# Regrouped probability chunks and reordered expert tables, weight transfers and splits in an attention, feed-forward and expert kernel

**Profile.** The page is one execution under the profiler, slowest core; times in us unless marked ns, Lnnn a source line. Parts: engine busy times, 40 slices in busy tenths (PEclk is TensorE's granted clock), DMA queues, the critical chain, the costliest instruction groups (busy, mean ns, idle before and its releaser), DMA issues.

```text
span 584.8 us, 12127 instructions
## 1 busy us (share of the span) xinstructions
PE 567.0 (97%) x3545; PEld 480.7 (82%) x3545; DVE 408.6 (70%) x1115; ACT 246.4 (42%) x626; POOL 234.1 (40%) x278
## 2 busy tenths in 40 slices
PE   8999999999999999999999999999999998999994
PEld 6667676766779999998998999899899976777772
DVE  5887878878761123784787388388549887499993
ACT  4676767667661121122122122122211451578671
POOL 4778677776852110130222022023113332244444
PEclk9999999999999999999999999999999999999998
DMA  6334435354305001002001100200101630799910
GB/s 172 103 121 127 136 106 145 99 137 125 108 28 174 1 37 72 2 1 109 2 1 39 69 0 0 108 0 0 72 37 31 258 127 5 275 415 416 401 57 19
DMA packets 32620, 60.39 MB, mean 103 GB/s; under 512 B 13821, under 2 KB 20093, under 8 KB 29392
## 3 DMA queue, kind: packets, MB, share of 16 engines
q1 hardware_dynamic: 30320, 57.51, 28.7%
q0 software_dynamic: 1856, 2.44, 1.3%
q10 hardware_dynamic: 416, 0.10, 0.1%
HBM read 50.36 MB, written 11.45 MB: 106 GB/s over the span
## 4 chain that ended last, share of the span: by engine, by line
PE 77%; ACT 7%; DVE 5%; issue 5%; DMA 2%; SPq 1%; DVEq 1%; POOL 1%; ACTq 1%; POOLq 0%
PE psS L1542 39%; PE psO L1425 8%; PE psT L1587 8%; PE psT L1446 7%; ACT prob L800 4%; PE psS L1587 4%; PE psS L1392 4%; PE psS L1379 3%; DMA raw<-wexp 2%; DVE wL L1216 2%; ACT wH L911 2%; PE psS L1613 1%; PE psS L1382 1%; PE psT L1613 1%; PE psO L1467 1%
## 5 line engine op out<-in xcount | busy, mean ns | idle before, releaser
L1542 PE MATMUL psS<-xsH,WH 128*128 128x384 f32 x432 | 145.9, 338 | 0.0
L1542 PE MATMUL psS<-xsH,WL 128*128 128x384 f32 x432 | 144.5, 335 | 0.0
L1542 PE MATMUL psS<-xsL,WH 128*128 128x384 f32 x432 | 144.5, 334 | 0.0
L665 POOL TENSOR_TENSOR hL<-hmax,hH 128x384 fp32r<-128x384 f32 x36 | 43.3, 1203 | 201.4 <-ACT hH L877 201.4
L1095 DVE SCALAR_TENSOR_TENSOR dot_junk<-xo,w9b 128x512 bf16<-128x512 f32 x135 | 98.5, 785 | 0.0
L598 POOL TENSOR_SCALAR prob<-prob,rinv 128x576 f32<-128x576 f32 (+2 forms) x144 | 82.2, 590 | 30.9 <-DVE rinv L1019 30.9
L1024 DVE TENSOR_REDUCE nmax<-psS 128x1 f32<-128x576 f32 (+2 forms) x144 | 66.3, 506 | 23.4 <-PE psS L1382 18.2
L1542 PEld LDWEIGHTS psS<-xsH,WH 128*128 128x128 f32 x432 | 81.1, 188 | 0.7 <-DVE xsL L1042 0.3
L1542 PEld LDWEIGHTS psS<-xsL,WH 128*128 128x128 f32 x432 | 81.1, 188 | 0.2
L1542 PEld LDWEIGHTS psS<-xsH,WL 128*128 128x128 f32 x432 | 81.1, 188 | 0.0
L800 ACT ACTIVATE prob<-psS,nmax 128x576 f32<-128x576 f32 (+2 forms) x144 | 76.8, 549 | 7.5 <-DVE nmax L1024 7.5
(11 more groups left out here) (202 smaller groups left out, 901.9 us busy)
## 6 DMA issues: line engine op xcount, KB each, us to landing
raw<-wexp SPq DMA_DIRECT2D x24, 1024.0 KB, 10.3
wst<-wpack SPq DMA_DIRECT2D x16, 384.0 KB, 3.2
kraw<-kT SPq DMA_DIRECT2D x16, 288.0 KB, 3.2
out<-xo SPq DMA_DIRECT2D x18, 256.0 KB, 2.1
x_rows<-xo SPq DMA_DIRECT2D x18, 256.0 KB, 2.3
vd<-v_main SPq DMA_DIRECT2D x16, 256.0 KB, 3.0
qd<-qT SPq DMA_DIRECT2D x16, 192.0 KB, 2.6
w9b<-w SPq DMA_DIRECT2D x1, 2304.0 KB, 8.8
```

The lines of the kernel that those rows point to most:

```text
L665: pool.tensor_tensor(hL[:, j, :], hmax[j % 2][:], f32(hH[:, j, :]), ALU.subtract).then_inc(h_lo, 1)
L1542: last = pe.matmul(psS[:, m, 0:TB], w_up(wb, m, kc, j), xb[:, kc, :], start=(kc == 0 and r == 0), stop=(kc == DC - 1 and r == 2))
```

**Starting point.**

| | us |
|---|---|
| median of 3 runs | 586.55 (585.45 to 587.07) |
| the profiled execution's own time | 586.89 |
| its span in the profile | 584.8 |
| TensorE matmul busy | 567.0 (97%) |
| VectorE busy | 408.6 (70%) |
| ScalarE busy | 246.4 (42%) |
| GpSimd busy | 234.1 (40%) |

**Task.**

```python
# attention: q, k, v are (4, 8, 576, 64)
scores = np.matmul(q, k.transpose(0, 1, 3, 2)) / np.sqrt(64)
scores = np.where(block_i >= block_j, scores, -1e9)       # blocks of 64
attn = np.exp(scores - scores.max(-1, keepdims=True))
x = np.matmul(attn / (attn.sum(-1, keepdims=True) + 1e-9), v)
x = x.transpose(0, 2, 1, 3).reshape(2304, 512)
# dense layer, d_ff 768
x = np.maximum(np.maximum(x @ w1, x @ w2), x @ w3) @ w_out
# experts: E = 8, F = 1024
do_compute = x @ w_skip > 0
xc = x[do_compute]
e_idx = np.argmax(xc @ w_gate, axis=1)                    # gate_w: its softmax probability
for e in range(E):
    mask = e_idx == e
    y[mask] = gate_w[mask, None] * (np.maximum(xc[mask] @ w1[e], 0) @ w2[e])
out = x; out[do_compute] = xc + y
```

**Modification.**

- Units of transposed probabilities: the fourth chunk of tile 4 moves from unit 3 to unit 5, which ScalarE now copies in two instructions. The exp that writes tile 4's probabilities waits for unit 5's transposes, and the value products wait for ScalarE's last unit ahead of chunk 3 of bank 1.
- SyncE reads the bases of rows 2 and 3 ahead; it waits for step 5 of the tables instead of their end, issues the second expert's weights with two register loads fewer, ahead of the third rows and of the read of n, and keeps one tile further ahead in the loop.
- VectorE makes the set tables before the last split of the early tile; in the loop it makes hidL's second half before its part of unit 3.
- GpSimd puts a tile's output ahead of the wait for g2_done and the count ex_lo3, where no new expert follows.

```diff
--- before.py
+++ after.py
@@ -72,7 +72,7 @@
 PART = [0, XC, SEQ]
 
 
-UNITS = [((0, 0, 4),), ((0, 4, 1), (1, 0, 1), (2, 0, 1)), ((3, 0, 4),), ((4, 0, 4),), ((5, 0, 3),), ((6, 0, 3),), ((7, 0, 2), (8, 0, 2))]
+UNITS = [((0, 0, 4),), ((0, 4, 1), (1, 0, 1), (2, 0, 1)), ((3, 0, 4),), ((4, 0, 3),), ((5, 0, 3),), ((4, 3, 1), (6, 0, 3)), ((7, 0, 2), (8, 0, 2))]
 UNIT_NORMED = [1, 3, 4, 5, 6, 7, 9]
 NU = len(UNITS)
 NU_DVE, NU_ACT = 4, 3
@@ -412,10 +412,14 @@
             if u == 6:
                 dst = PT[:, :, P:P + 2 * PSTEP].rearrange("p h (c s) -> p h c s", s=PSTEP)[:, :, :, 0:P]
                 return [(dst, turned(0, 4).rearrange("p (h c q) -> p h c q", h=2, c=2))]
-            h, i = TILES[UNITS[u][0][0]]
-            n = i + 1
-            dst = PT[:, h, P * i:P * i + n * PSTEP].rearrange("p (c s) -> p c s", s=PSTEP)[:, :, 0:P]
-            return [(dst, turned(0, n).rearrange("p (c q) -> p c q", c=n))]
+            parts, col = [], 0
+            for k, c0, n in UNITS[u]:
+                h, i = TILES[k]
+                first = P * i + c0 * PSTEP
+                dst = PT[:, h, first:first + n * PSTEP].rearrange("p (c s) -> p c s", s=PSTEP)[:, :, 0:P]
+                parts.append((dst, turned(col, n).rearrange("p (c q) -> p c q", c=n)))
+                col += n
+            return parts
 
 
         @block.sync
@@ -497,8 +501,10 @@
             store_block(NB - 1)
 
 
-            def load_rows(i):
-                base = sp.value_load(tab_base[0:1, ds(i, 1)], min_val=0, max_val=E * REGION - P)
+            def rows_base(i):
+                return sp.value_load(tab_base[0:1, ds(i, 1)], min_val=0, max_val=E * REGION - P)
+
+            def load_rows(i, base):
                 sp.dma_start(rows[:, ds(i, 1), :].rearrange("p o c -> p (o c)"), token_list[ds(base, P), :]).then_inc(rows_in, 16)
 
             for tt in range(TT):
@@ -515,8 +521,11 @@
                 new = sp.value_load(tab_new[0:1, ds(i + 1, 1)], min_val=0, max_val=1)
                 with sp.If(new):
                     e = sp.value_load(tab_e[0:1, ds(i + 1, 1)], min_val=0, max_val=E - 1)
-                    sets = sp.value_load(tab_sets[0:1, ds(i, 1)], min_val=1, max_val=E + 1)
-                    prev = sp.value_load(tab_prev[0:1, ds(i + 1, 1)], min_val=0, max_val=NTILE_MAX)
+                    if isinstance(i, int) and i == 0:
+                        sets, prev = 1, 0
+                    else:
+                        sets = sp.value_load(tab_sets[0:1, ds(i, 1)], min_val=1, max_val=E + 1)
+                        prev = sp.value_load(tab_prev[0:1, ds(i + 1, 1)], min_val=0, max_val=NTILE_MAX)
                     loaded = known(sp, 16 * sets)
                     for u in range(4):
 
@@ -528,18 +537,21 @@
                         sp.wait_ge(raw_in[u], loaded)
                         load_unit(e, u, sets + 1, raw_in[u])
 
-            for k in range(2, 4):
-                sp.wait_ge(rows_in, 16 * k - 16)
-                load_rows(k)
-            sp.wait_ge(sets_ready, 1)
+            second, third = rows_base(2), rows_base(3)
+            sp.wait_ge(rows_in, 16)
+            load_rows(2, second)
+            sp.wait_ge(set_step, 5)
+            load_next_set(0)
+            sp.wait_ge(rows_in, 32)
+            load_rows(3, third)
+            load_next_set(1)
             n = sp.value_load(tab_n[0:1, 0:1], min_val=2, max_val=NTILE_MAX)
-            load_next_set(0)
             with sp.Fori(1, n) as i:
-                load_next_set(i)
                 landed = known(sp, 16 * i + 32)
                 sp.wait_ge(slots_ready, 1)
                 sp.wait_ge(rows_in, landed)
-                load_rows(i + 3)
+                load_rows(i + 3, rows_base(i + 3))
+                load_next_set(i + 1)
 
             rows_loaded = known(sp, 16 * n + 32)
             sp.wait_ge(slots_ready, 1)
@@ -774,15 +786,22 @@
                 pool.wait_ge(slots_ready, 1)
                 pool.wait_ge(y_out, landed)
                 pool.sem_inc(put_turn, 1)
-                split_if_new(i + 1, new, sets)
                 done = known(pool, i + 1)
+                finished = known(pool, 2 * i + 2)
 
                 def put_slot(slot):
                     pool.wait_ge(slots_ready, 1)
                     pool.wait_ge(y_done, done)
                     put(slot % 2, rows_ring[:, slot:slot + 1])
 
-                in_slot(i, put_slot)
+                with pool.If(new):
+                    split_last_unit(i + 1, sets)
+                    in_slot(i, put_slot)
+                with pool.Else():
+                    in_slot(i, put_slot)
+                    pool.wait_ge(slots_ready, 1)
+                    pool.wait_ge(g2_done, finished)
+                    pool.sem_inc(ex_lo3, 1)
 
             all_sent = known(pool, 16 * n)
             pool.wait_ge(slots_ready, 1)
@@ -797,6 +816,9 @@
             def exps(n, t, g):
                 for k in GROUPS[g]:
                     act.wait_ge(max_done, NBLK * n + BANK_END[k])
+                    if k == 4 and not (isinstance(n, int) and n == 0):
+
+                        act.wait_ge(t_done, NU * n - NU + 6)
                     act.activation(p_like_s(k), s_tile(g, k), ACT.Exp, bias=nmax[t][:, k:k + 1], scale=1.0,
                                    accum_out=sums[t][:, k:k + 1]).then_inc(exp_done, 1)
 
@@ -1329,12 +1351,12 @@
             slot_tables()
             hidden_lo(0, 0)
             hidden_lo(0, 1)
+            set_tables()
             dve.wait_ge(ex_hi, 4)
             dve.tensor_tensor(wL[3][:].rearrange("p c n -> p (c n)"), raw_set(3, 1),
                               f32(wH[3][:]).rearrange("p c n -> p (c n)"), ALU.subtract).then_inc(ex_lo3_early, 1)
             dve.wait_ge(ex_lo3_early, 1)
             dve.sem_inc(ex_lo3_first, 1)
-            set_tables()
 
             dve.wait_ge(sets_ready, 1)
             n = dve.value_load(tab_n[0:1, 0:1], min_val=2, max_val=NTILE_MAX)
@@ -1350,13 +1372,13 @@
                 tile_unit_lo(i, half, 2)
                 next_half = dve.value_load(tab_raw[0:1, ds(i + 1, 1)], min_val=0, max_val=2)
                 hidden_lo(i, 0)
+                hidden_lo(i, 1)
                 with dve.If(half):
                     dve.wait_ge(ex_hi, 4 * i + 4)
                     dve.tensor_tensor(wL[3][:, 0:2].rearrange("p c n -> p (c n)"), raw_set(3, half)[:, 0:UC // 2],
                                       f32(wH[3][:, 0:2]).rearrange("p c n -> p (c n)"), ALU.subtract).then_inc(ex_lo3_first, 1)
                 with dve.Else():
                     dve.sem_inc(ex_lo3_first, 1)
-                hidden_lo(i, 1)
                 x_lo(i + 1, psT[:, 0, :])
                 with dve.If(next_half):
                     unit_lo(i + 1, 0, next_half)
@@ -1417,10 +1439,12 @@
                     pe.wait_ge(xt_done, n)
                 for bank, c, b0 in PV_JOBS:
                     first, end = (O_SPLIT, NBLK) if bank else (0, O_SPLIT)
+                    if (bank, c) == (1, 3):
+
+                        pe.wait_ge(pt_act, NU_ACT * n + NU_ACT)
                     if (bank, c) == (0, 0):
 
                         pe.wait_ge(pt_dve, NU_DVE * n + NU_DVE)
-                        pe.wait_ge(pt_act, NU_ACT * n + NU_ACT)
                     for h in range(2):
                         last = pe.matmul(psO[h * HD:(h + 1) * HD, bank, (b0 - first) * BLOCK:(end - first) * BLOCK],
                                          vd[t][:, h, c, :], PT[:, h, PSTEP * c + b0 * BLOCK:PSTEP * c + end * BLOCK],
```

**After the run.** The edit saved 1.0% of the run time.

| | before | after |
|---|---|---|
| median, us | 586.47 (585.45 to 587.07, 4 runs) | 580.37 (580.21 to 580.65, 4 runs) |
| span in the profile, us | 584.8 | 578.2 |
| ratio | | 0.9899, 95% interval 0.9883 to 0.9915 |

The account below looks back on a forecast made before the run. The prediction took TensorE to bound the kernel almost everywhere, so only waits reaching it count. Its terms, -1.5 - 1.3 - 2.0 - 0.2 + 0.4 = -4.6 us, gave 582.0 us from 586.55, range 579.5 to 584.8.

Parts of the forecast that it names:

- Attention: In head pairs, ScalarE's shorter copy of unit 3 saves 0.1 us on each of some 15 pairs: -1.5 us.
- Second expert's weights: At the second expert's start, transfers issued some 5 us earlier remove TensorE's 1.27 us wait for hidH: -1.3 us.
- Later tiles: In five expert tiles with new weights, not the last, hidL ahead of the half split saves about 0.5 us each: -2.0 us.
- GpSimd's shorter way: At the kernel's end, GpSimd's shorter way to the last output gives perhaps 0.2 us.
- The first gather: In the expert part, the earlier weights' transfers meet the first gather, on which TensorE waits: a loss of +0.4 us.

**Why the prediction was right, and where one term was wrong.**

The forecast was 582.0 us and faster, by four gains and one loss that add to 4.6 us. The measured time is 580.37 us against 586.47 us, 6.1 us less, in the range and on the right side. The mechanism of three of the gains held; the loss was a gain, and that is most of the 1.5 us between forecast and measurement.

**The main cause** is that waits of TensorE fell away in three places, none of which alone makes up half of the gain: 1.9 us for ScalarE's exps in attention, 1.1 us for the first gathered rows and 1.3 us for hidH at the second expert's weights, and 1.1 us for hidL in the later tiles, 5.4 us in all. By the two profiles, which lie 6.6 us apart, the stretches became shorter by this: attention 1.8 us; the stretch from the first gather to the end of tile 2, with its weights, 2.3 us (gather and transposes 1.1 us less, 0.3 us given back on VectorE, tile 2 shorter by 1.5 us); the later tiles with new weights 1.7 us. The sum is 5.8 us, and 0.6 us lies ahead of the first transposes, 0.1 us at the end. Put back one at a time, the three parts cost 1.8 us (the grouping of the units), 2.2 us (the set tables and SyncE's part together) and 2.4 us (hidL's order) in their profiles.

**Attention, -1.5 us forecast, -1.8 us measured.** The step was that one chunk less in ScalarE's unit 3 lets the six exps, and with them the next scores, start earlier, 0.1 us in each pair. With the grouping of the units put back alone the pair took 10.28 us in place of 10.15, TensorE's 12 waits for the exps came back, 0.16 us each, and the kernel took 582.15 us beside about 580.0 for the changed one on that chip. ScalarE's extra copy stayed off the path. One reading was wrong without harm: the chunk was said to move to a place where TensorE waits on VectorE, and the wait that its transpose fills was that of 0.16 us for ScalarE's exps.

**Second expert's weights, -1.3 us forecast, -1.5 us measured in tile 2.** The step was that TensorE's wait of 1.27 us for hidH goes when the transfers start earlier. They start at 494.39 in place of 500.42, 3.6 us earlier after the 2.4 us gained ahead of it, and not the 5 us that were forecast. It takes both parts: with only SyncE's part put back (its wait for the end of the tables, the rows issued first, the further register reads), weights left 3.25 us later, ScalarE waited for three of four units, tile 2 took 14.44 us in place of 12.45, and the kernel 582.21 us. With only the tables put back they left 2.4 us later, tile 2 took 13.10 us and the kernel 581.72 us. Put back together the two cost 2.2 us in the profile and not the 3.7 us of their sum; by the times it is 3.2 us for 3.9, within the noise.

**Later tiles, -2.0 us forecast, -1.7 us measured.** The step was that hidL's second half no longer stands behind a split of 3.36 us. The period of these tiles went from 12.99 to 12.42 us, from tile 3 to tile 6 in three periods. The forecast counted a fourth, tile 2, where in the kernel before another wait, for hidH, had already covered this one; its hidL products started 1.01 us after the group before them. In the kernel without that first wait the fourth is real: hidL's order put back alone cost 2.2 us in tiles 2 to 5, and the kernel took 582.62 us. That the last tile would hardly gain held: GpSimd's way from its split to the last output sets the end there (8.36 us before, 8.09 us after), and it starts as early as VectorE's third unit of that tile allows.

**GpSimd's shorter way, -0.2 us forecast, nothing seen.** The time between its last gather and its last output went from 2.24 to 2.09 us. But with GpSimd's change in place and only hidL's order put back it was 2.23 us, and the way from its split to the last output 8.35 us, as before; so this 0.1 to 0.3 us comes with hidL's order. GpSimd's change was not tried alone.

**The first gather, +0.4 us forecast, -1.1 us measured: the step that failed.** It held that the earlier transfers of weights would meet the gather on which TensorE waits. They did not, for the weights are issued at 494.39, after the gather's rows were in. The timeline shows what was overlooked. Before, VectorE's split ran from 491.39 to 493.66 and GpSimd's issue of the gather from 492.47 to 494.58, 2.11 us, ending 0.92 us after the split. Now the tables stand in the split's place, the issue starts first and takes 1.05 us. With the tables put back it took 1.76 us and ended 0.93 us after the split; with the split held until the gather had landed it took 1.05 us with the tables still late. This is the sign error of the sum. The Trainium skill, SBUF — State Buffer, section "SBUF: two separate sides", says that VectorE and GpSimd hold a shared port pair as a lock, and that the first to start keeps it for its whole instruction. The same page of the Trainium skill, section "Who interferes with whom", says that a VectorE operation with both inputs in SBUF meets GpSimd's reads. The ends at 0.92 and 0.93 us after the split agree with that. The other order does not show it: the split that started 0.69 us into the issue took 2.27 us, no longer than in the kernel before. That section of the Trainium skill also reports a tensor_tensor as not stalling a DMA of GpSimd's and infers why; for the indirect gathers here the measurement decides otherwise.

A small loss was overlooked too: VectorE's register reads now come behind the split, and xgL of tile 1 starts 1.30 us after xgH's copy starts (494.82 and 493.52), where it was 0.63 us (497.81 and 497.18). Tile 1 takes 12.88 us for 12.54, 0.3 us.

**What is left open:** the 0.6 us ahead of the first transposes. In eight profiles, all with the same code in that place, these start between 11.5 and 12.2 us, so it looks like the spread of single executions; no run isolates it. It is no part of what was forecast. By the medians the gain is 6.1 us, so the sum of the terms, 5.9 us without it, fits.

**What to carry to other kernels.**

Where the busiest engine shows 97%, look at the distance between equal groups of its work: a group that starts 0.4 us late in each tile is worth more than a large idle time on another engine. Before an operation of VectorE is moved, read which operations of GpSimd run beside it, DMA issues above all. When a transfer starts late, follow the issuing engine's register reads as well as the semaphore it waits for, with what stands ahead of them in its program, and expect that two changes which bring forward the same transfer overlap in their worth.

**What the runs showed of the hardware.**

- GpSimd's issue of an indirect gather took 1.01 to 1.05 us where no VectorE operation with both inputs in SBUF was running when it started, and 1.76, 1.89 and 2.11 us when the 2.27 us split was, with an end 0.92 to 0.93 us behind the end of the split in all three. The gather of a tile with new weights in the changed kernel shows the same: 2.33 us from 506.74, 0.91 us behind the end of a split at 508.16. So does the early tile's gather, which runs beside short products of VectorE with both inputs in SBUF (dot_junk): 1.54 us from 463.40, 0.92 us behind the end of the one that ran when it started (0.69 us from 463.33). A split that starts 0.69 us after the issue does not slow it (1.05 us).
- Weights' transfers in flight did not lengthen that issue: in the changed kernel it took 1.01 us at 495.83, with the weights under way since 494.39.
- Beside GpSimd's half of unit 3, 2.40 us, VectorE's half took 3.36 us; started 1.8 us behind GpSimd's instead of 0.1, it took 1.72 us and ended at about the same distance from GpSimd's end, 1.1 us.
- In the kernel whose split was held until the gather had landed, TensorE waited 1.74 us, worked for 1.9 us and waited 2.34 us. The granted clock was 1.00 up to the end of the first wait (495.6 us), fell to 0.50, the lower of its two levels (1.2 GHz), within the products behind it, stayed there through the second wait up to 502 us, and was full (2.4 GHz) again from 503 us; a group of four products took 2.07 us in place of 1.07. The waits of 1.06 and 1.27 us in the kernel before left it at 1.00.
